# The first expert stage opens with gathers that read the resident index table; weights are asked for first, the embedding and the dummy send come behind the first tiles

## Chip, cores and metric

One core of a Trainium2 chip. The metric is the device time of one execution of the program in microseconds (us). Engines: TensorE (PE), VectorE (DVE), ScalarE (ACT), GpSimd (POOL) and SyncE (SP), whose part here is to issue transfers. Each has a program of its own, and they meet in semaphores.

## The reference, cut to what matters

```
def _moe_ref(x, modality_id, w_gate, modality_bias, w1, w2):
    logits = x @ w_gate + modality_bias[modality_id]
    e_idx = np.argmax(logits, axis=1)
    gate_w = softmax(logits)[np.arange(N), e_idx]
    for e in range(E):
        mask = e_idx == e
        if not mask.any():
            continue
        out[mask] = gate_w[mask, None] * (np.maximum(x[mask] @ w1[e], 0.0) @ w2[e])

def reference(...):
    x = _attn_ref(x, v, pos_emb, w1, w2).reshape(B * S, D)   # FFT convolution, times x
    x = _moe_ref(x, ...)                                      # first experts
    return _moe2_ref(x, expert_emb, tau, w1, w2)              # logits = xn @ en.T / tau, second experts
```

There are N = 22912 rows of D = 128, E = 8 experts and F = 1024 hidden values, all in float32. `xn` and `en` are the rows of `x` and of the expert embedding, each divided by its norm. With the inputs given, the first experts get 22094, 7 and 811 rows, and five get none; all eight of the second layer get rows.

## The kernel before, in words

Four stages follow each other: the convolution, the first routing, the first experts and the second experts. The diff touches the third, `routed_experts`, and one size of the second.

**What the routing leaves.** It writes a table `k.where` into on-chip memory: 128 partitions by 4 columns (`TA`) for each tile of 512 rows (`T`). An entry is the row number of the attention result that stands there. Every expert's rows are padded to whole tiles, and the pads point at row 0. It also leaves a plan (`k.plans[0]`): the number of tile at which each section (one expert) starts and ends, and its expert. Here there are 47 tiles in three sections: tiles 0 to 43, tile 44, tiles 45 and 46. Every engine walks the sections in the same way (`sections`, L1303), and reads their numbers with `value_load`; `enter` is what it does on entering one, `body(g)` what it does for tile g.

**One tile.** POOL gathers it from memory in four indirect transfers into the one buffer `x`, by the one index buffer `at` (`gather`, L1767). PE turns it (`turn`, L1464), ACT and DVE split it into a rounded part and a rest, and PE makes 8 chunks of the hidden layer (`up`: three products each) and adds them up (`down`: three products each). ACT applies the relu and rounds (`hidden`, L1556), DVE makes the rest (L1659). In the middle of tile g, PE turns the result of tile g-1 back (`send_back`), with the expert embedding in the same product (`to_rows`), so that the second routing of tile g-1 is done beside: ACT squares the rows (`rows`), POOL takes the root (`norms`, L1777), DVE computes logits, gate and place (`factor` to `place`), and POOL sends the rows to memory in four indirect transfers (`send`, L1760). Tile -1 doesn't exist: its dummy values go nowhere, since their index is out of bounds.

**Order of the transfers.** `body(g)` of POOL begins with the gather for tile g+2, then sends tile g-1 with the root of tile g-1's successor in between. PE turns tile g+1 in the middle of `body(g)`, after four `up`. SP fills `at` for the next gather once the last one has landed (`load_at`, L1433). Two gathers and the dummy send stand ahead of the loop on POOL (L1782 to L1788).

**Weights.** `w_raw` holds one expert's raw weights, of 512 KB each for w1 and w2 (`load_weights`, L1426). ACT and DVE split them into `w_hi` and `w_lo`, which there are twice. On entering section s, SP waits until the split of section s's own weights is done, asks for those of section s+1, and then walks the section's tiles with `load_at`. On entering section s, ACT and DVE split the weights of section s+1 before the section's first tile (`enter`, L1587 and L1710).

**The opening.** SP waits for the memsets of DVE (`zeroed`), loads the embedding, tau and the first `at`, then the weights of section 0. ACT squares the embedding, waits until PE has turned it, and only then splits the weights. PE turns the embedding before tile 0.

Of the kernel before, what the change touches and what calls it, by code (L numbers as in the profile page):

```python
# [12 lines left out]
U32 = mybir.dt.uint32  # L13
# [8 lines left out]
NE = 8  # L22
# [29 lines left out]
HEIGHT = LEAST + NE * CAP  # L52
PITCH = 160
TMAX = (N + NE * (T - 1)) // T
NHI = TA * (TMAX + 2)
NWG = 104
LANES = 2
ROUND = 1.5 * 2.0 ** 23
# [1280 lines left out]
def routed_experts(ctx, nc, io, k, work, block, src, dst):  # L1339
# [11 lines left out]
    def sem(n):  # L1351
        return ctx.enter_context(nc.semaphore(f"moe_{n}"))
# [24 lines left out]
    w_hi_done = sem("w_hi_done")  # L1377
    w_ready = sem("w_ready")
    zeroed = sem("zeroed")
    emb_sq = sem("emb_sq")  # L1380
    emb_root = sem("emb_root")
    emb_unit = sem("emb_unit")
# [36 lines left out]

    @block.sync  # L1420
    def _(sp):
        sp.wait_ge(zeroed, 1)
        sp.dma_start(emb[0:NE, :], io["expert_emb"]).then_inc(setup_in, 16)
        sp.dma_start(itau[:], io["tau"].to_broadcast([128, 1])).then_inc(setup_in, 16)

        def load_weights(s):  # L1426
            e = sp.value_load(plan[0:1, bass.ds(s + EXPERTS, 1)], min_val=0, max_val=NE - 1)
            sp.dma_start(w_raw[:, 0, :], io["moe_w1"][bass.ds(e, 1)].rearrange("e d f -> d (e f)")
                         ).then_inc(w_in[0], 16)
            sp.dma_start(w_raw[:, 1, :], io["moe_w2"][bass.ds(e, 1)].rearrange("e p f -> p (e f)")  # L1430
                         ).then_inc(w_in[1], 16)

        def load_at(g):  # L1433

            sp.wait_ge(x_in, g * XN)
            at_g = sp.snap(sp.to_reg(g * TA), min_val=0, max_val=NHI - TA)
            sp.dma_start(at[:], k.where[:, bass.ds(at_g, TA)]).then_inc(at_in, 16)

        sp.dma_start(at[:], k.where[:, 0:TA]).then_inc(at_in, 16)
        load_weights(0)  # L1440

        def enter(s, q, start, end):

            after = sp.value_load(plan[0:1, bass.ds(s + (ENDS + 2), 1)], min_val=0, max_val=MAXT)
            with sp.If(end < after):
                sp.wait_ge(w_ready, s * 2 + 2)
                load_weights(s + 1)
            with sp.Fori(start, end) as g:
                load_at(g + 1)

        sections(sp, plan, enter, None)
        g = total(sp, plan)
        load_at(g + 1)
        first.sync_total = g

    @block.tensor
    def _(pe):
        pe.sem_inc(xt_done, 1)
        pe.sem_inc(dn_done, HC)
        pe.wait_ge(emb_unit, 1)  # L1460
        nc.tensor.transpose(pback[:, 0, 0:128], emb[:], k.identity[:]).then_inc(emb_turned, 1)
        pe.wait_ge(emb_ready, 1)

        def turn(n):  # L1464

            pe.wait_ge(x_in, n * XN)
            for a in range(TA):
                mm = nc.tensor.transpose(px[:, a * 128:(a + 1) * 128], x[:, a, 0:D], k.identity[:])  # L1468
            mm.then_inc(xt_done, 1)

        def up(g, q, c):

            pe.wait_ge(hlo_done, g * HC + (HC + c - 3))
            w = slice(c * 128, (c + 1) * 128)
            products(nc, pe, ph[c % 4][:], w_hi[q][:, 0, w], w_lo[q][:, 0, w], x_hi[:], x_lo[:], True, True,
                     (xlo_done, g + 1) if c == 0 else None).then_inc(up_done, 1)

        def down(g, q, c):

            pe.wait_ge(hhi_done, g * HC + (c + 1))  # L1480
            w = slice(c * 128, (c + 1) * 128)
            products(nc, pe, po[:], w_hi[q][:, 1, w], w_lo[q][:, 1, w], h_hi[c][:], h_lo[c][:], c == 0, c == HC - 1,
                     (hlo_done, g * HC + (HC + c + 1))).then_inc(dn_done, 1)

        def send_back(g):

            pe.wait_ge(ot_done, g + 1)
            pe.wait_ge(o_done, g + 1)
            pe.wait_ge(placed, g + 1)
            for a in range(TA):  # L1490
                mm = nc.tensor.matmul(pgroups[:, a // 2, a % 2, :], oT[:, a * 128:(a + 1) * 128], to_rows[:],  # L1491
                                      start=True, stop=True)
            mm.then_inc(back_done, 1)

        def send_rank(g):

            pe.wait_ge(oh_done, g + 1)
            pe.wait_ge(o_done, g + 2)
            r.rank(nc, k, prank).then_inc(rank_done, 1)

        turn(1)

        def body(g, q, s, start):
            pe.wait_ge(w_ready, s * 2 + 1)
            pe.wait_ge(xhi_done, g + 1)
            for c in range(4):
                up(g, q, c)
            send_back(g)
            turn(g + 2)
            pe.wait_ge(w_ready, s * 2 + 2)  # L1510
            down(g, q, 0)
            for c in range(4, HC):
                up(g, q, c)
                down(g, q, c - 3)
            down(g, q, HC - 3)
            send_rank(g)
            down(g, q, HC - 2)
            down(g, q, HC - 1)

        sections(pe, plan, None, body)  # L1520
        g = total(pe, plan)
        send_back(g)
        first.tensor_total = g
        first.send_rank = lambda: send_rank(g)

    @block.scalar
    def _(act):
        act.wait_ge(setup_in, 32)
        nc.scalar.activation(sq[:, 0, :], emb[:], ACT.Square, accum_out=emb_ss[:]).then_inc(emb_sq, 1)
        act.wait_ge(emb_turned, 1)  # L1530
        nc.scalar.activation(to_rows[:, 0:D], k.identity[:], ACT.Copy)
        nc.scalar.activation(to_rows[:, D:W], pback[:, 0, 0:NE], ACT.Copy).then_inc(emb_ready, 1)
        act.wait_ge(zeroed, 1)
        act.sem_inc(ot_done, 1)
        act.sem_inc(out_done, 1)
# [57 lines left out]
        split_weights(1, 0, 0)  # L1593
        turn(1)
        numbers_on(1, True)

        def body(g, q, s, start):
            for c in range(HC):
# [18 lines left out]
    @block.vector  # L1617
    def _(dve):
        ch = Chain(dve, chain)
        ch.step(nc.vector.memset(oT[:], 0.0))  # L1620
        ch.step(nc.vector.memset(out[:], 0.0))
        ch.step(nc.vector.memset(idx[:], BIG))
        ch.step(nc.vector.memset(meta_b[:], 0.0))
        ch.step(nc.vector.memset(r.oh[:], 0.0))
        ch.step(nc.vector.memset(emb[:], 0.0))
        ch.step(nc.vector.memset(half[:], 0.5))
        ch.settle()
        nc.vector.memset(meta_b[:, :, 0:1], float(BIG)).then_inc(zeroed, 1)
        dve.sem_inc(x_free, 1)
        dve.sem_inc(o_done, 1)  # L1630
        dve.sem_inc(hlo_done, HC)
        dve.sem_inc(placed, 1)
# [20 lines left out]

        def numbers_on(n):

            dve.wait_ge(x_free, n + 1)
            nc.vector.tensor_copy(meta_a[:], meta_c[:]).then_inc(numbered, 1)

        def hidden(g, c):  # L1659
# [96 lines left out]
    @block.gpsimd  # L1756
    def _(pool):
        last_row = pool.to_reg(HEIGHT - 1)

        def send(lo=0, hi=TA):  # L1760

            for a in range(lo, hi):
                pool.indirect_dma_start(dst, bass.IndirectOffsetOnAxis(ap=idx[:, a:a + 1].bitcast(U32), axis=0),  # L1763
                                        out[:, a, 0:ROW], None, bounds_check=last_row, oob_is_err=False
                                        ).then_inc(sent, 16)

        def gather(n):  # L1767

            pool.wait_ge(at_in, n * 16)
            pool.wait_ge(x_free, n)  # L1770
            pool.sem_inc(gathering, 1)
            for a in range(TA):
                pool.indirect_dma_start(x[:, a, :], None, src,  # L1773
                                        bass.IndirectOffsetOnAxis(ap=at[:, a:a + 1].bitcast(U32), axis=0),
                                        bounds_check=NB * 128, oob_is_err=False).then_inc(x_in, 16)

        def norms(g):  # L1777

            pool.wait_ge(ss_done, g + 1)
            nc.gpsimd.tensor_tensor(out=norm[:], in0=ss[:], in1=half[:], op=ALU.pow).then_inc(norm_done, 1)  # L1780

        gather(1)  # L1782
        pool.wait_ge(emb_sq, 1)
        nc.gpsimd.tensor_tensor(out=emb_ss[:], in0=emb_ss[:], in1=half[:, 0:1], op=ALU.pow).then_inc(emb_root, 1)
        pool.wait_ge(zeroed, 1)
        send()
        gather(2)
        norms(0)  # L1788

        def body(g, q, s, start):  # L1790
            gather(g + 3)
            pool.wait_ge(placed, g + 2)
            pool.wait_ge(out_done, g + 2)
            pool.sem_inc(issued, 1)
            send(0, TA - 1)
            norms(g + 1)
            send(TA - 1, TA)

        sections(pool, plan, None, body)
        g = total(pool, plan)  # L1800
        pool.wait_ge(placed, g + 2)
        pool.wait_ge(out_done, g + 2)
        pool.sem_inc(issued, 1)
        send()

        def landed():

            pool.wait_ge(x_in, g * XN + (2 * XN))
            pool.wait_ge(sent, g * (16 * TA) + 2 * 16 * TA)
            pool.sem_inc(issued, 1)  # L1810

        first.landed = landed
# [402 lines left out]
```

## Time and profile before

| | |
|---|---|
| median of 3 runs | 1989.72 us (1987.98 to 1990.98) |
| the profiled execution's own time | 1991.85 us |
| its span | 1990.1 us, 37156 instructions |
| mean granted clock of TensorE | 0.966 of full speed |
| PE busy | 1843.1 us, 93% of the span |
| DVE, ACT, POOL busy | 1474.9 us (74%), 1186.0 us (60%), 907.3 us (46%) |

The page divides the span into 40 slices of 49.75 us each; the opening of the first expert stage, at 738 us, lies at the end of the fifteenth. A chain of waits follows the work that ended last back in time; a timeline lists instructions by their start. "L" and a number is a line of the kernel.

### The profile page before, as it was taken

What the parts mean: (1) busy time and instruction counts of PE and PEld (TensorE: products, weight loads), DVE (VectorE), ACT (ScalarE), POOL (GpSimd) and SP (SyncE); (2) the same over time, 40 slices, a digit from 0 to 9 for tenths busy, and PEclk for the clock granted to TensorE, in tenths of its full rate; (3) what the DMA queues carried; (4) which work ended last, traced back from release to release, by engine and by line L of the source; (5) the groups of instructions that cost most, each with busy time, mean ns of one, the idle gap of its engine ahead of it and who ended that gap; (6) DMA issues with size and microseconds to landing.
All of it is one profiled execution on the core that took longest, in us unless ns stands there. A gap on an engine that the chain in (4) does not pass through costs nothing.

```text
span 1990.1 us, 37156 instructions
## 1 busy us (share of the span) xinstructions
PE 1843.1 (93%) x10045; PEld 1465.2 (74%) x10046; DVE 1474.9 (74%) x3255; ACT 1186.0 (60%) x2458; POOL 907.3 (46%) x877
## 2 busy tenths in 40 slices
PE   8999999999938667999999999987999999999996
PEld 5777776677718555888888888866788888788785
DVE  4658999999943785776777677666677777777775
ACT  1785555555513245777777777765566666666664
POOL 1446555555400005777777777765333333333333
PEclk9999999999978798999999999998999999999998
DMA  2003455555549501111111111133211121121211
GB/s 88 1 9 97 108 125 122 122 123 125 108 61 243 80 18 54 48 48 46 47 48 48 45 48 48 45 66 70 80 48 43 45 63 44 43 82 48 80 60 49
DMA packets 233511, 138.07 MB, mean 69 GB/s; under 512 B 142312, under 2 KB 221234, under 8 KB 233314
## 3 DMA queue, kind: packets, MB, share of 16 engines
q1 hardware_dynamic: 209618, 96.51, 20.6%
q0 software_dynamic: 21952, 39.76, 7.0%
q10 hardware_dynamic: 1872, 0.93, 0.2%
q8 instruction: 38, 0.62, 0.1%
q14 instruction: 31, 0.25, 0.0%
HBM read 96.17 MB, written 43.09 MB: 70 GB/s over the span
## 4 chain that ended last, share of the span: by engine, by line
PE 54%; issue 3%; DMA 2%; POOL 1%; DVE 1%; SPq 1%; ACT 1%; POOLq 0%; DVEq 0%; ACTq 0%
PE moe_ph L1326 8%; PE moe_po L1326 8%; PE moe_po L1330 8%; PE moe_ph L1330 8%; PE moe_ph L1327 8%; PE moe_po L1327 8%; PE moe_pback L1491 2%; PE moe_pback L1944 1%; PE moe_px L1922 1%; PE moe_px L1468 1%; DMA moe_x<-attention,moe_at 1%; POOL rows L1763 0%; POOL moe_x L1773 0%; DMA moe_w_raw<-in_moe_w 0%; DMA moe_at<-k_where 0%
## 5 line engine op out<-in xcount | busy, mean ns | idle before, releaser
L2128 POOL DMA_INDIRECT out<-moe_o,moe_idx x196 | 193.2, 986 | 396.0 <-DVE moe_o L2072 347.8
L2062 DVE SCALAR_TENSOR_TENSOR moe_h_lo<-moe_ph,moe_h_hi 128x512 fp32r<-128x512 f32 x384 | 260.2, 689 | 135.5 <-ACT moe_h_hi L2001 128.2
L1326 PE MATMUL moe_ph<-moe_x_hi,moe_w_hi 128*128 128x512 f32 x760 | 310.5, 409 | 18.2 <-issue 13.3
L1326 PE MATMUL moe_po<-moe_h_hi,moe_w_hi 128*128 128x512 f32 x760 | 307.0, 404 | 1.5 <-ACT moe_h_hi L2001 1.5
L2001 ACT ACTIVATE moe_h_hi<-moe_ph 128x512 fp32r<-128x512 f32 x384 | 230.0, 599 | 120.6 <-PE moe_ph L1330 112.6
L1330 PE MATMUL moe_po<-moe_h_lo,moe_w_hi 128*128 128x512 f32 x760 | 299.1, 394 | 1.5 <-DVE moe_h_lo L1662 1.3
L1330 PE MATMUL moe_ph<-moe_x_lo,moe_w_hi 128*128 128x512 f32 x760 | 299.6, 394 | 0.0
L1327 PE MATMUL moe_ph<-moe_x_hi,moe_w_lo 128*128 128x512 f32 x760 | 299.6, 394 | 0.0
L1327 PE MATMUL moe_po<-moe_h_hi,moe_w_lo 128*128 128x512 f32 x760 | 298.1, 392 | 0.0
L1773 POOL DMA_INDIRECT moe_x<-attention,moe_at x196 | 199.1, 1016 | 212.3 <-issue 202.9
L1662 DVE SCALAR_TENSOR_TENSOR moe_h_lo<-moe_ph,moe_h_hi 128x512 fp32r<-128x512 f32 x376 | 257.0, 689 | 40.2 <-ACT moe_h_hi L1560 34.3
L1560 ACT ACTIVATE moe_h_hi<-moe_ph 128x512 fp32r<-128x512 f32 x376 | 224.9, 604 | 89.6 <-PE moe_ph L1330 75.4
L1763 POOL DMA_INDIRECT rows<-moe_out,moe_r_idx x196 | 199.9, 1020 | 102.2 <-DVE moe_r_idx L713 56.5
L320 PEld LDWEIGHTS ps<-dft_rows_sb,W 107*119 107x119 f32 x1536 | 172.8, 187 | 19.9 <-issue 19.9
L320 PE MATMUL ps<-dft_rows_sb,W 107*119 107x108 f32 x1536 | 178.1, 270 | 6.7 <-DVE W L450 5.5
L1326 PEld LDWEIGHTS moe_ph<-moe_x_hi,moe_w_hi 128*128 128x128 f32 x760 | 144.6, 190 | 51.2 <-issue 21.4
L1330 PEld LDWEIGHTS moe_po<-moe_h_lo,moe_w_hi 128*128 128x128 f32 x760 | 143.2, 188 | 37.4 <-DVE moe_h_lo L1662 4.2
L1330 PEld LDWEIGHTS moe_ph<-moe_x_lo,moe_w_hi 128*128 128x128 f32 x760 | 144.5, 190 | 31.9 <-DVE moe_x_lo L1651 0.2
L1326 PEld LDWEIGHTS moe_po<-moe_h_hi,moe_w_hi 128*128 128x128 f32 x760 | 143.2, 188 | 28.8 <-ACT moe_h_hi L2001 1.9
L1327 PEld LDWEIGHTS moe_ph<-moe_x_hi,moe_w_lo 128*128 128x128 f32 x760 | 145.1, 191 | 26.1
L1327 PEld LDWEIGHTS moe_po<-moe_h_hi,moe_w_lo 128*128 128x128 f32 x760 | 143.7, 189 | 27.5
L333 PE MATMUL ps<-A,dft_cols_sb 119*109 119x432 f32 x384 | 155.4, 527 | 0.3 <-DVE POOLED L482 0.3
(237 smaller groups left out, 3286.1 us busy)
## 6 DMA issues: line engine op xcount, KB each, us to landing
moe_x<-rows SPq DMA_DIRECT2D x49, 260.0 KB, 2.8
X<-in_x SPq DMA_DIRECT2D x64, 192.5 KB, 5.2
V<-in_v SPq DMA_DIRECT2D x64, 192.5 KB, 4.2
XF<-in_xf SPq DMA_DIRECT2D x64, 192.5 KB, 2.5
moe_w_raw<-in_moe_w SPq DMA_DIRECT2D x24, 512.0 KB, 4.4
r_x<-attention SPq DMA_DIRECT2D x23, 512.0 KB, 4.1
attention<-POOLED SPq DMA_DIRECT2D x48, 220.0 KB
moe_x<-attention,moe_at POOLq DMA_INDIRECT x196, 2.6
```

The source lines that it names most:

```text
L320: mm = nc.tensor.matmul(p[0:KW, a, c * 2 * H1:(c + 1) * 2 * H1], W[g % 2][0:N1, a, c, 0:KW], dft_rows[0:N1, :], start=True, stop=True)
L333: mm = nc.tensor.matmul(p[0:N2, x, 0:F4], dft_cols[0:KW, x * N2:(x + 1) * N2], A[g % 2][0:KW, :, :, x, :].rearrange("p a c f -> p (a c) f" ...
L1326: nc.tensor.matmul(o, hi, m_hi, start=start, stop=False)
L1327: nc.tensor.matmul(o, lo, m_hi, start=False, stop=False)
L1330: return nc.tensor.matmul(o, hi, m_lo, start=False, stop=stop)
L1560: nc.scalar.activation(h_hi[c][:], ph[c % 4][:], ACT.Relu).then_inc(hhi_done, 1)
L1662: nc.vector.scalar_tensor_tensor(out=h_lo[c][:], in0=ph[c % 4][:], scalar=0.0, in1=h_hi[c][:].bitcast(F32), op0=ALU.max, op1=ALU.subtract) ...
L1763: pool.indirect_dma_start(dst, bass.IndirectOffsetOnAxis(ap=idx[:, a:a + 1].bitcast(U32), axis=0), out[:, a, 0:ROW], None, bounds_check=la ...
L1773: pool.indirect_dma_start(x[:, a, :], None, src, bass.IndirectOffsetOnAxis(ap=at[:, a:a + 1].bitcast(U32), axis=0), bounds_check=NB * 128, ...
L2001: nc.scalar.activation(h_hi[c][:], ph[c % 4][:], ACT.Relu).then_inc(hhi_done, 1)
L2062: nc.vector.scalar_tensor_tensor(out=h_lo[c][:], in0=ph[c % 4][:], scalar=0.0, in1=h_hi[c][:].bitcast(F32), op0=ALU.max, op1=ALU.subtract) ...
L2128: pool.indirect_dma_start(dst, bass.IndirectOffsetOnAxis(ap=idx[:, a:a + 1].bitcast(U32), axis=0), o[:, a, :], None, bounds_check=last_row ...
```

## The change

- SP no longer waits before its first request: the weights of section 0 are asked for first, then, after a memset of the embedding's tile alone (`emb_zeroed`), the embedding, tau, and the index columns of tile 2.
- POOL's first two gathers take their indices from `k.where` itself. The root of the embedding stands between them, the root of tile 0's predecessor and the dummy send behind them. The gather in `body(g)` is still for tile g+2.
- SP's loop reads the index columns of tile g+3, once the gather for tile g+2 has landed (`load_at(g + 3)`; before: `load_at(g + 1)`, once the gather for tile g had landed). The last load behind the loop is gone.
- PE turns tile 0 first, then the embedding, and ACT copies the turned embedding after splitting the weights and tile 0.
- DVE no longer gives `x_free` a first count of its own; the waits on it count one less. DVE's memsets of `half` and `emb` come first.
- The table has four columns more.

```diff
-NHI = TA * (TMAX + 2)
+NHI = TA * (TMAX + 3)
@@ SP
-        sp.wait_ge(zeroed, 1)
-        sp.dma_start(emb[0:NE, :], io["expert_emb"]).then_inc(setup_in, 16)
-        sp.dma_start(itau[:], io["tau"].to_broadcast([128, 1])).then_inc(setup_in, 16)
-        sp.dma_start(at[:], k.where[:, 0:TA]).then_inc(at_in, 16)
         load_weights(0)
+        sp.wait_ge(emb_zeroed, 1)
+        sp.dma_start(emb[0:NE, :], io["expert_emb"]).then_inc(setup_in, 16)
+        sp.dma_start(itau[:], io["tau"].to_broadcast([128, 1])).then_inc(setup_in, 16)
+        sp.dma_start(at[:], k.where[:, 2 * TA:3 * TA]).then_inc(at_in, 16)
@@ SP, enter
             with sp.Fori(start, end) as g:
-                load_at(g + 1)
+                load_at(g + 3)
-        g = total(sp, plan)
-        load_at(g + 1)
@@ PE
-        pe.wait_ge(emb_unit, 1)
-        nc.tensor.transpose(pback[:, 0, 0:128], emb[:], k.identity[:]).then_inc(emb_turned, 1)
-        pe.wait_ge(emb_ready, 1)
         turn(1)
+        pe.wait_ge(emb_unit, 1)
+        nc.tensor.transpose(pback[:, 0, 0:128], emb[:], k.identity[:]).then_inc(emb_turned, 1)
+        pe.wait_ge(emb_ready, 1)
@@ ACT
-        act.wait_ge(emb_turned, 1)
         nc.scalar.activation(to_rows[:, 0:D], k.identity[:], ACT.Copy)
-        nc.scalar.activation(to_rows[:, D:W], pback[:, 0, 0:NE], ACT.Copy).then_inc(emb_ready, 1)
         act.wait_ge(zeroed, 1)
...
         split_weights(1, 0, 0)
         turn(1)
         numbers_on(1, True)
+        act.wait_ge(emb_turned, 1)
+        nc.scalar.activation(to_rows[:, D:W], pback[:, 0, 0:NE], ACT.Copy).then_inc(emb_ready, 1)
@@ POOL
+        def gather(g):
+            pool.wait_ge(at_in, g * 16 + 16)
+            pool.wait_ge(x_free, g + 2)
+            pool.sem_inc(gathering, 1)
+            gather_by(at)
...
-        gather(1)
+        gather_by(k.where[:, 0:TA])
         pool.wait_ge(emb_sq, 1)
         nc.gpsimd.tensor_tensor(out=emb_ss[:], ...).then_inc(emb_root, 1)
+        pool.wait_ge(x_free, 1)
+        gather_by(k.where[:, TA:2 * TA])
+        norms(0)
         pool.wait_ge(zeroed, 1)
         send()
-        gather(2)
-        norms(0)
         def body(g, q, s, start):
-            gather(g + 3)
+            gather(g)
```

## Rows read from the trace of the kernel before

**Rows 1.** The page, busy time and share of the span.
```profile
PE 1843.1 (93%) x10045; PEld 1465.2 (74%) x10046; DVE 1474.9 (74%) x3255; ACT 1186.0 (60%) x2458; POOL 907.3 (46%) x877
```

**Rows 2.** Timeline of PE, 735 to 800 us: start us, us, engine, line, operation, idle time before.
```profile
783.24 0.60 PE L1468 MATMUL moe_px<-k_identity,moe_x 128*128 128x128 f32 x4
...
795.78 0.60 PE L1468 MATMUL moe_px<-k_identity,moe_x 128*128 128x128 f32 x4
```

**Rows 3.** Timeline of SP's queue, 708 to 790 us.
```profile
742.73 0.36 SPq L1428 DMA_DIRECT2D moe_w_raw<-in_moe_w  x1
...
755.77 0.35 SPq L1428 DMA_DIRECT2D moe_w_raw<-in_moe_w  x1
```

**Rows 4.** SP's reads of the plan, line 1427: count, ns min/median/max, first and last start.
```profile
L1427 SPq TENSOR_LOAD <-k_plan x3: 267/272/739, 741.5 to 1304.9; - x3
```

**Rows 5.** Chain of waits, 737 to 786 us: start us, us, what.
```profile
757.00 4.27 DMA moe_at<-k_where
...
766.14 2.46 DMA moe_x<-attention,moe_at
```

**Rows 6.** Timeline of ACT, 708 to 790 us.
```profile
742.95 0.31 ACT L1529 ACTIVATE moe_sq<-moe_emb 128x128 f32<-128x128 f32 x1 [7.45 <-DMA moe_itau<-in_tau]
...
751.22 0.31 ACT L1531 ACTIVATE moe_to_rows<-k_identity 128x128 f32<-128x128 f32 x1 [7.87 <-PE moe_pback L1461]
...
751.50 1.99 ACT L1542 ACTIVATE moe_w_hi<-moe_w_raw 128x1024 fp32r<-128x1024 f32 x2
...
759.83 1.06 ACT L1542 ACTIVATE moe_w_hi<-moe_w_raw 128x1024 fp32r<-128x1024 f32 x1 [5.75 <-DMA moe_w_raw<-in_moe_w]
...
765.27 0.25 ACT L1568 ACTIVATION_READ_ACCUMULATOR moe_sq<-moe_pback,moe_meta_b 128x1 f32 x1
```

**Rows 7.** Timeline of DVE, 708 to 790 us.
```profile
738.67 0.48 DVE L1620 MEMSET moe_oT<- 128x512 f32 x1 [0.69 <-PEq L900]
...
752.58 2.36 DVE L1645 TENSOR_TENSOR moe_w_lo<-moe_w_raw,moe_w_hi 128x1024 fp32r<-128x1024 f32 x2 [1.92 <-ACT moe_w_hi L1542]
```

**Rows 8.** Timeline of PE, the opening.
```profile
754.85 0.79 PE L1326 MATMUL moe_ph<-moe_x_hi,moe_w_hi 128*128 128x512 f32 x1 [2.08 <-ACT moe_x_hi L1554]
...
768.65 1.12 PE L1468 MATMUL moe_px<-k_identity,moe_x 128*128 128x128 f32 x4 [7.79 <-DMA moe_x<-attention,moe_at]
```

**Rows 9.** Timeline of POOL, 708 to 790 us.
```profile
752.73 1.93 POOL L1763 DMA_INDIRECT rows<-moe_out,moe_r_idx  x1 [0.30 <-issue]
...
762.17 1.05 POOL L1773 DMA_INDIRECT moe_x<-attention,moe_at  x1 [6.22 <-DMA moe_at<-k_where]
...
767.16 1.05 POOL L1780 TENSOR_TENSOR moe_norm<-moe_ss,moe_half 128x4 f32<-128x4 f32 x1
```

**Rows 10.** Windows: stretch, its us, busy us of PE, PEld, DVE, ACT, POOL, granted clock, DMA.
```profile
766.00:767.00 1.00, 0.00 (x0) 0.00 (x0) 0.00 (x0) 0.65 (x4) 0.86 (x1) 0.57 0.26 81
...
772.00:773.00 1.00, 1.00 (x4) 0.71 (x4) 0.01 (x1) 0.60 (x1) 0.69 (x2) 0.52 0.00 0
```

**Rows 11.** SP's loads of index columns, line 1437, 1290 to 1305 us and 1320 to 1335 us.
```profile
L1437 SPq DMA_DIRECT2D moe_at<-k_where x1: 496/496/496, 1301.8 to 1301.8; - x1
...
L1437 SPq DMA_DIRECT2D moe_at<-k_where x1: 510/510/510, 1325.4 to 1325.4; - x1
```

**Rows 12.** Timeline of SP's queue, 1280 to 1400 us.
```profile
1305.58 0.35 SPq L1428 DMA_DIRECT2D moe_w_raw<-in_moe_w  x1
```

**Rows 13.** Chain of waits, 1296 to 1350 us.
```profile
1309.69 6.18 DMA moe_x<-attention,moe_at
```

**Rows 14.** Timelines of ACT and PE at the change to the second section.
```profile
1327.29 2.01 ACT L1542 ACTIVATE moe_w_hi<-moe_w_raw 128x1024 fp32r<-128x1024 f32 x2 [1.62 <-issue]
...
1331.42 0.50 PE L1330 MATMUL moe_po<-moe_h_lo,moe_w_hi 128*128 128x512 f32 x1 [0.85 <-DVE moe_h_lo L1662]
```

**Rows 15.** Timelines of POOL and SP at the end of the stage.
```profile
1367.88 1.01 POOL L1773 DMA_INDIRECT moe_x<-attention,moe_at  x1 [0.30 <-issue]
...
1376.95 0.40 SPq L1874 DMA_DIRECT2D moe_x<-rows  x1
```

More of the change, by code:

```diff
@@ L1379, in routed_experts @@
     zeroed = sem("zeroed")
+    emb_zeroed = sem("emb_zeroed")
     emb_sq = sem("emb_sq")
@@ L1448, in enter @@
             with sp.Fori(start, end) as g:
-                load_at(g + 1)
+                load_at(g + 3)
         sections(sp, plan, enter, None)
-        g = total(sp, plan)
-        load_at(g + 1)
-        first.sync_total = g
+        first.sync_total = total(sp, plan)
     @block.tensor
@@ L1619, in _ @@
         ch = Chain(dve, chain)
+        ch.step(nc.vector.memset(half[:], 0.5))
+        nc.vector.memset(emb[:], 0.0).then_inc(emb_zeroed, 1)
         ch.step(nc.vector.memset(oT[:], 0.0))
@@ L1624, in _ @@
         ch.step(nc.vector.memset(r.oh[:], 0.0))
-        ch.step(nc.vector.memset(emb[:], 0.0))
-        ch.step(nc.vector.memset(half[:], 0.5))
         ch.settle()
         nc.vector.memset(meta_b[:, :, 0:1], float(BIG)).then_inc(zeroed, 1)
-        dve.sem_inc(x_free, 1)
         dve.sem_inc(o_done, 1)
@@ L1654, in numbers_on @@
         def numbers_on(n):
-            dve.wait_ge(x_free, n + 1)
+            dve.wait_ge(x_free, n)
             nc.vector.tensor_copy(meta_a[:], meta_c[:]).then_inc(numbered, 1)
@@ L1765, in send, with gather_by @@
                                         ).then_inc(sent, 16)
[L1767 to L1771, printed above, removed]
+        def gather_by(index):
             for a in range(TA):
                 pool.indirect_dma_start(x[:, a, :], None, src,
-                                        bass.IndirectOffsetOnAxis(ap=at[:, a:a + 1].bitcast(U32), axis=0),
+                                        bass.IndirectOffsetOnAxis(ap=index[:, a:a + 1].bitcast(U32), axis=0),
                                         bounds_check=NB * 128, oob_is_err=False).then_inc(x_in, 16)
+        def gather(g):
[3 more added lines that the diff above has]
+            gather_by(at)
         def norms(g):
```

## The prediction

> **What bounds the kernel now.** I read the page first: PE is busy for 93% of the span [rows 1], so a microsecond is won where PE stands still. Then I read the timelines of all engines around the opening of the first expert stage. In full swing PE turns one tile every 12.54 us (783.24 to 795.78) [rows 2], and no other engine sets that pace. In the opening PE makes its first product at 754.85, stops at 760.86, and takes up work at 768.65 with the turn of tile 1, after 7.79 us of waiting for its gather [rows 8]. The chain of waits says why: that gather waits for an index load, which stands behind the second weights on SP's queue and takes 4.27 us [rows 5]. Beside it runs a second chain: ACT does not split the first weights until PE has turned the embedding (7.87 us of idle time before 751.22, then the splits at 751.50) [rows 6]. Last I followed the changed loop on SP to the places where a section changes. That is where the diff costs something.
>
> **Part 1, the opening.** I work out where PE turns tile 2, at 783.24 before [rows 2], since from there on both kernels run alike.
>
> - SP is free at about 738.5, when the stage opens (DVE's first memset is at 738.67 [rows 7]). Reading the plan and issuing took 1.2 us (741.5 [rows 4] to 742.73 [rows 3]). The weights are thus asked for at 739.75 instead of 742.73.
> - The embedding and tau now go out behind the weights. No row of before shows them there; the nearest is the small index load behind the second weights: landed at 761.27 [rows 5], 5.5 us after the first weight issue at 755.77 [rows 3]. So tau lands at 739.75 + 5.5, about 745.3. The bound below is the first weights alone, 4.1 us after issue (755.77 [rows 3] to 759.83 [rows 6]); the bound above is the slowest landing behind weights that I found, 6.18 us [rows 13] from the issue of tau at about 741.0, which gives 747.2. I take 745.3, the row of the same kind.
> - ACT squares the embedding and copies the identity (0.8 us in all, an estimate from 0.31 us a copy [rows 6]) and splits from 746.1, against 751.50: 5.4 earlier. DVE ended the rests at 754.94 [rows 7]; the embedding's four small steps now stand ahead of them, hidden but for 0.1 us. The weights are ready at 749.6: 5.3 us earlier.
> - Everything behind that moves by 5.3 us: SP's request for the second weights (755.77 [rows 3]), ACT's splits of them (759.83), the relus, and the squares, which ended at 765.52 [rows 6], now 760.2. The first gather and PE's turn of the embedding don't stand in this chain. The first gather starts 0.9 us after its release (761.27 to 762.17 [rows 5, 9]), so at 739.4, and its four parts, at 1.32 us a part (762.17 to 766.14 [rows 5, 9]) and 2.46 us of landing [rows 5], end at about 746. The second gather waits for ACT's read of tile 0, at 749, starts at 749.9 and has landed at 756.3.
> - PE's first product followed ACT's copy of the embedding by 3.2 us (751.6 to 754.85 [rows 6, 8]); that copy now comes at 749, so the product at 752.2. After 6.0 us of products (754.85 to 760.86) PE turns tile 1 at 758.2 without a wait, 10.4 us earlier than 768.65 [rows 8], and without the fall of its clock, which had gone to 0.57 at 766 and was at 0.52 at 772 [rows 10]. It then wants tile 2 at 758.2 + 12.54 = 770.8.
> - Tile 2 isn't there. Its gather now stands behind the root (1.05 us [rows 9]) and the dummy send on POOL: 760.2 + 1.2 + 0.2 = 761.6 for the first of four sends, 5.2 us of sends to 766.8, then about 1 us until the gather starts (0.3 if the loop's reads of the plan are hidden, 1.9 if not), then 3.97 + 2.46 us [rows 5, 9]. That is 774.3. One send of before took 1.93 us, not 1.0 [rows 9]; if this is that send's own price, it adds 0.9.
>
> The turn of tile 2 comes at 774.4 against 783.24: **8.8 us earlier**, between 7.9 and 9.6 by these bounds, and with tau's landing between 6.9 and 11. PE's new stall is 3.6 us. It stays once: the next tile lands at about 786.2, and PE wants it at 774.4 + 12.54 = 786.9.
>
> **Part 2, the change of section.** SP now loads indices two tiles further ahead in the same loop, and each load waits for the gather before it. It therefore leaves the first section only when tile 45 has landed (its index load: 1325.4), not tile 43 (1301.8) [rows 11]: 23.6 us later. The request for the third section's weights stands behind that loop: 1305.58 [rows 12] becomes 1329.2. ACT splits these weights on entering the second section, at 1327.29 [rows 14], ahead of every relu of tile 44. Before, the 16 us between landing and split covered the load; that cover is gone.
>
> Something comes back. The load collided with the gather of tile 44, which took 6.18 us to land [rows 13] where 2.46 is usual [rows 5]. Without it PE and the next gather come earlier, by nothing or by up to 3.7 us; I take 0.9, since POOL's sends stand between. So: request 1328.3, first half landed at 1332.4 (4.1 us), second at 1333.6 (5.3 us, a little under the index load's 5.5), its split done at 1334.7 (1.05 us), relus from there instead of from 1329.3 [rows 14]: 5.4 us later. PE's product that waits for the first rest goes from 1331.42 [rows 14] to 1336.6: **5.2 us later**, between 3.5 and 7. PE stands still for about 7 us by then. In the opening its clock had fallen to the lower level 5 to 6 us after it stopped, and was there until 772.9, 4.3 us after it took up work again [rows 8, 10]. So some seven products run at 0.43 instead of 0.23 us: 1.4 us, between 0 and 2. Part 2 costs 6.6 us. The other changes of section have no weights behind them.
>
> The Trainium skill ("DMA: Bandwidth & Descriptors", Queues, rings and completion order) says that a queue's descriptors are consumed in ring order on each DMA engine, and that a semaphore's count lands only after every earlier write of that engine, across its queues. The index load of 4.27 us behind the weights [rows 5] agrees. By it tau lands no earlier than the weights, against the bound of 4.1 us above, and the gather of tile 44 gets back what the collision took.
>
> **Part 3, the end of the stage.** SP's last index load now waits for the last gather, whose last part starts at 1367.88; with up to 6.18 us to land [rows 13, 15] and 2 to 3 us of plan reads it would be past at 1376 to 1377, and its next request was at 1376.95 [rows 15]. 0 to 0.7 us; I take 0. Four more columns to clear, and DVE's shorter count, cost nothing: they stand beside PE's work. So does the wait for the embedding alone (`emb_zeroed`): DVE has done it by about 739.1, SP asks for the embedding at 740.6.
>
> **Sum.** -8.8 + 6.6 = -2.2 us. The profiled execution's own time is 1991.85, its span 1990.1; the sum gives 1989.65 for it. It stands 2.1 us above the median of 1989.72, and the same difference from the median gives **1987.5**.
>
> **Rivals.** A measurement of this kernel can tell about 0.2%, 4 us, from no change.
>
> - **The opening is bound by PE, not by POOL.** If the root and the dummy send come out earlier than I think, PE turns tile 2 at 770.8, 12.5 us earlier: 1989.72 - 12.5 + 6.6 = 1983.8. For it: POOL is idle from 755 to 760. Against: the send can't start before ACT's squares, which hang on the second weights.
> - **The section change is free.** If SP leaves its loop in time, the whole 8.8 us stay: 1980.9. For it: only one load of weights lies there. Against: rows 11 and 14 leave 1.9 us between tile 45's landing and ACT's split, and a landing alone takes 5.3.
> - **The section change costs more than the opening gives (the slower side).** Place: ACT's splits of the third section's weights. If the load there takes 1.9 us longer (half of what the collided gather lost, 6.18 against 2.46), if PE's clock is low for the full 4.3 us, and SP's last wait shows too, the price is 5.2 + 1.9 + 2.0 + 0.7 = 9.8 us: 1989.72 - 8.8 + 9.8 = 1990.7. It decides as soon as part 2 costs over 8.8 us. For it: PE's low clock after idle time. Against: the load of before landed in 4.1 us beside a gather.
> - **The change doesn't do what it says in the opening.** If tau and the embedding come late behind weights and gather, so that ACT's splits don't move, only part 2 is left: 1996.3. Against: even the upper bound of tau's landing, 747.2, leaves 3.4 us.
>
> **Chances.** Forecast 0.50; PE-bound opening 0.12; free section change 0.10; costlier section change 0.22; no gain in the opening 0.06. Of the forecast's own cases an eighth lies beyond -4 us. Faster by over 0.2%: 0.10 + 0.11 + 0.06 = 0.27. Slower by over 0.2%: 0.06 + 0.02 = 0.08. The rest, 0.65, is within. The forecast's own range is 1984.5 to 1990; to hold 8 in 10 it goes from 1983.2 to 1991.2.
>
> **What would show it.** In the profile of the changed kernel: ACT's first split near 746 and ready weights near 750; PE's turn of tile 1 without a wait; a wait of 3 to 4 us of PE for the gather at the turn of tile 2, 36 us after the stage opens, not 45. At the second section: SP's weight request 3 us after the index load for tile 46, ACT waiting for `moe_w_raw` for some 7 us, DVE's rest and PE behind it, and a low clock after. I am wrong if ACT finds the weights there, or if PE doesn't stand still at tile 2.

## The result, and the profile after

| | before | after |
|---|---|---|
| median | 1989.78 us of 12 runs (1987.98 to 1991.31) | 1985.55 us of 12 runs (1983.53 to 1989.57) |
| ratio | | 0.998, interval [0.9972, 0.9989] |
| the profiled execution's own time, span | 1991.85, 1990.1 | 1984.12, 1982.3 |
| mean granted clock | 0.966 | 0.970 |

The changed kernel takes 4.2 us less; by the interval of the ratio 2.2 to 5.6. I predicted 1987.5 (1983.2 to 1991.2), 2.2 us less.

The page's busy shares barely show it: all are what they were in per cent. PE has 6 us less of busy time, at the same count of instructions [rows 1]:

```profile
PE 1836.9 (93%) x10045; PEld 1459.3 (74%) x10046; DVE 1475.7 (74%) x3255; ACT 1185.4 (60%) x2458; POOL 907.5 (46%) x877
```

**A common zero.** The two executions differ ahead of the changed code already. The last thing that the routing does is DVE's cast into the table. Timelines of DVE, the kernel before and then the changed one (start us, us, engine, line, operation, idle time before):

```profile
737.61 0.37 DVE L1270 CAST k_where<-r_psx 128x208 int32<-128x208 f32 x1 [1.75 <-PE r_psx L1061]
```

```profile
735.28 0.38 DVE L1270 CAST k_where<-r_psx 128x208 int32<-128x208 f32 x1 [1.75 <-PE r_psx L1061]
```

In nine profiled executions of eight kernels it came anywhere between 735.3 and 738.0, and the kernel before, the only one without the four columns more, lies among the others; so I take this as chance and not the change. From here on, "+" times count from each execution's own cast, and where traces are compared, it is by these.

**The opening.** Timeline of ACT: tau lands, the split follows (before at 742.95 and 751.50 [rows 6], which is +5.3 and +13.9).

```profile
742.92 0.31 ACT L1526 ACTIVATE moe_sq<-moe_emb 128x128 f32<-128x128 f32 x1 [9.75 <-DMA moe_itau<-in_tau]
...
743.43 1.99 ACT L1537 ACTIVATE moe_w_hi<-moe_w_raw 128x1024 fp32r<-128x1024 f32 x2
```

Timeline of PE: the first product, then the turns of tiles 1, 2 and 3 (before [rows 2, 8]).

```profile
749.24 0.79 PE L1326 MATMUL moe_ph<-moe_x_hi,moe_w_hi 128*128 128x512 f32 x1 [3.96 <-issue]
...
754.51 0.60 PE L1462 MATMUL moe_px<-k_identity,moe_x 128*128 128x128 f32 x4
...
770.96 0.66 PE L1462 MATMUL moe_px<-k_identity,moe_x 128*128 128x128 f32 x4 [2.11 <-DMA moe_x<-attention,moe_at]
...
783.94 0.60 PE L1462 MATMUL moe_px<-k_identity,moe_x 128*128 128x128 f32 x4
```

Tile 2 is turned at +35.68 instead of +45.63: 9.95 us earlier. The stop of 7.79 us is gone, and a new one of 2.11 us stands at tile 2. What released it is on POOL (before [rows 9]):

```profile
757.93 1.04 POOL L1780 TENSOR_TENSOR moe_norm<-moe_ss,moe_half 128x4 f32<-128x4 f32 x1 [5.85 <-ACT moe_sq L1563]
759.16 1.05 POOL L1759 DMA_INDIRECT rows<-moe_out,moe_r_idx  x1 [0.19 <-issue]
...
763.09 0.98 POOL L1759 DMA_INDIRECT rows<-moe_out,moe_r_idx  x1 [0.30 <-issue]
764.37 1.05 POOL L1766 DMA_INDIRECT moe_x<-attention,moe_at  x1 [0.30 <-issue]
```

POOL stands idle for 5.85 us, takes the root, and only then works through four dummy sends (759.16 to 764.37, 5.2 us). The gather that PE waits for stands behind them.

**The change of section.** Timelines of SP, ACT and PE (columns as above), before in [rows 12, 14]:

```profile
1316.79 0.34 SPq L1425 DMA_DIRECT2D moe_w_raw<-in_moe_w  x1
```

```profile
1320.54 1.06 ACT L1537 ACTIVATE moe_w_hi<-moe_w_raw 128x1024 fp32r<-128x1024 f32 x1 [8.51 <-DMA moe_w_raw<-in_moe_w]
```

```profile
1323.41 0.79 PE L1326 MATMUL moe_po<-moe_h_hi,moe_w_hi 128*128 128x512 f32 x1 [6.83 <-ACT moe_h_hi L1555]
1324.78 0.79 PE L1330 MATMUL moe_po<-moe_h_lo,moe_w_hi 128*128 128x512 f32 x1 [0.15 <-DVE moe_h_lo L1658]
...
1336.28 0.49 PE L1326 MATMUL moe_ph<-moe_x_hi,moe_w_hi 128*128 128x512 f32 x1 [1.09 <-issue]
```

SP asks for the third section's weights at +581.51 instead of +567.97. PE runs 9.5 us ahead by then, so against PE the request has lost 23 us. ACT waits 8.51 us for them, PE 6.83 us for ACT. The two products above take 0.79 us each instead of 0.50, and the windows (stretch, its us, busy us of PE, PEld, DVE, ACT, POOL, granted clock, DMA share, GB/s) show why:

```profile
1323.00:1325.00 2.00, 1.44 (x3) 0.72 (x4) 2.00 (x3) 2.00 (x6) 0.00 (x0) 0.50 0.01 4
1325.00:1327.00 2.00, 2.00 (x5) 1.60 (x6) 1.52 (x3) 2.00 (x12) 0.70 (x1) 0.50 0.00 0
1327.00:1329.00 2.00, 2.00 (x6) 1.53 (x5) 1.40 (x6) 0.93 (x4) 1.50 (x3) 0.50 0.00 0
1329.00:1331.00 2.00, 2.00 (x9) 1.58 (x9) 1.22 (x5) 0.73 (x2) 1.69 (x2) 0.92 0.24 70
```

The clock is at its lower level, 1.2 GHz, until about 1329.

### The profile page after: what moved, and what is told of

The parts are those of the page before. It is cut to its first block, busy times and chain, and to the rows that moved or that the text cites. A ratio compares the mean times of both kernels' runs of the same rounds, so it can differ in the third digit from the quotient of the medians.

```text
span 1982.3 us, 37149 instructions
## 1 busy us (share of the span) xinstructions
PE 1836.9 (93%) x10045; PEld 1459.3 (74%) x10046; DVE 1475.7 (74%) x3255; ACT 1185.4 (60%) x2458; POOL 907.5 (46%) x877
## 4 chain that ended last, share of the span: by engine, by line
PE 53%; issue 3%; POOL 2%; DMA 2%; SPq 1%; ACT 1%; DVE 1%; POOLq 0%; DVEq 0%; ACTq 0%
PE moe_ph L1326 8%; PE moe_po L1326 8%; PE moe_po L1330 8%; PE moe_ph L1330 8%; PE moe_ph L1327 8%; PE moe_po L1327 8%; PE moe_pback L1485 2%; PE moe_pback L1945 1%; POOL moe_x L1766 1%; PE moe_px L1923 1%; PE moe_px L1462 1%; DMA moe_w_raw<-in_moe_w 1%; POOL rows L1759 1%; DMA moe_x<-attention,moe_at 0%; ACT moe_sq L1563 0%
## 5 line engine op out<-in xcount | busy, mean ns | idle before, releaser
L1766 POOL DMA_INDIRECT moe_x<-attention,moe_at x188 | 191.2, 1017 | 57.6 <-issue 57.6
L1326 PEld LDWEIGHTS moe_po<-moe_h_hi,moe_w_hi 128*128 128x128 f32 x760 | 143.5, 189 | 36.9 <-ACT moe_h_hi L1555 7.2
L1327 PEld LDWEIGHTS moe_ph<-moe_x_hi,moe_w_lo 128*128 128x128 f32 x760 | 144.5, 190 | 26.2
```

The source lines that it names most:

```text
L1326: nc.tensor.matmul(o, hi, m_hi, start=start, stop=False)
L1327: nc.tensor.matmul(o, lo, m_hi, start=False, stop=False)
L1766: pool.indirect_dma_start(x[:, a, :], None, src, bass.IndirectOffsetOnAxis(ap=index[:, a:a + 1].bitcast(U32), axis=0), bounds_check=NB * 1 ...
```

## The experiments

My theory: the opening gives some 10 us, and SP's loop takes most of it back, since it looks two tiles further ahead and holds the third section's weights. The table holds what was read from PE's timeline in every kernel, counted from the cast. "Product 3" is the third product that PE makes behind the split of the third section's weights (at 1331.42 in [rows 14]), "section 3" the first product of the third section, and "next stage" the first turn of the stage behind. Each row's marks come from one profiled execution, its median and ratio from all its runs.

| kernel | tile 2 | tile 3 | product 3 | section 3 | next stage | median us, ratio to before |
|---|---|---|---|---|---|---|
| before | 45.63 | 58.17 | 593.81 | 603.98 | 642.27 | 1989.78 |
| changed | 35.68 | 48.66 | 589.50 | 601.00 | 637.87 | 1985.55, [0.9972, 0.9989] |
| changed, again | 35.74 | 49.80 | 591.15 | 602.47 | 639.72 | 1987.06, [0.9974, 0.9992] |
| loop alone | 45.84 | 58.37 | 599.67 | 610.11 | 647.58 | 1994.87, [1.0011, 1.0031] |
| changed, short loop | 35.60 | 49.78 | 585.27 | 595.44 | 634.28 | 1980.36, [0.9936, 0.9963] |
| table gathers alone, short loop | 34.36 | 46.90 | 582.24 | 592.43 | 629.73 | 1976.29, [0.9917, 0.9945] |
| changed, early dummy send | 33.39 | 45.92 | 586.89 | 598.61 | 635.75 | 1982.69, [0.9946, 0.9973] |
| short loop, early dummy send | 33.58 | 46.11 | 581.87 | 592.05 | 630.54 | 1976.03, [0.9918, 0.9945] |
| the same, weights unchained | 32.55 | 45.08 | 580.58 | 590.75 | 629.22 | 1977.20, [0.9918, 0.9945] |

The kernel before, beside these groups of runs, had medians of 1990.82 (19 runs; rows three to six) and 1990.79 us (9 runs; the last three).

### The changed kernel again

> The changed kernel once more, beside the experiments of this group, so that they have a pair on the same chip. Both theories: the same ratio to the kernel before as the first time, 0.998 (0.9972 to 0.9989), about 1985.6 us. The profiled execution stood 2.43 us ahead of the one before when the first expert stage opened (DVE's first memset at 736.24 against 738.67), in code that the change does not touch. If this is chance of one execution, the memset comes anywhere from 736 to 739 here; if the four columns more in the table or another layout make it, it comes near 736.2 again.

The ratio is 0.9983 and came as expected. The cast stood at 736.18, between the others, which fits chance. Something else showed. PE's stop at tile 2 took 2.38 us, hardly more than the first time (2.11), but here the clock fell behind it, and tile 3 came 1.1 us later. PE's timeline and windows of this execution:

```profile
771.92 1.12 PE L1462 MATMUL moe_px<-k_identity,moe_x 128*128 128x128 f32 x4 [2.38 <-DMA moe_x<-attention,moe_at]
```

```profile
771.00:772.00 1.00, 0.08 (x1) 0.09 (x2) 0.00 (x0) 1.00 (x6) 0.69 (x2) 0.87 0.08 28
772.00:773.00 1.00, 1.00 (x5) 1.00 (x6) 0.00 (x0) 0.21 (x2) 0.72 (x1) 0.50 0.02 1
...
774.00:775.00 1.00, 1.00 (x4) 0.71 (x4) 0.00 (x0) 0.00 (x0) 0.98 (x2) 0.50 0.02 1
```

In the first execution the granted clock stays at 1.00 in the same place:

```profile
772.00:773.00 1.00, 1.00 (x6) 0.84 (x5) 0.00 (x0) 0.00 (x0) 0.70 (x2) 1.00 0.10 3
```

So one kernel has two outcomes here, 1.1 us apart.

### SP's loop: undone in the changed kernel, and alone in the kernel before

On the changed kernel:

```diff
             with sp.Fori(start, end) as g:
-                load_at(g + 3)
+                with sp.If(g > 1):
+                    load_at(g + 1)
         sections(sp, plan, enter, None)
-        first.sync_total = total(sp, plan)
+        g = total(sp, plan)
+        load_at(g + 1)
+        load_at(g + 2)
+        first.sync_total = g
```

> The changed kernel with one thing undone: SP's loop asks for the index columns of tile g+1 again (from the third tile on, since the first two gathers read the table), and the last two loads come behind the loop. SP then leaves the first section when tile 43 has landed. Theory (the loop that looks two tiles further ahead delays the third section's weights and takes back most of what the opening gives): SP's weight request at the section change comes some 24 us earlier relative to PE, ACT does not wait for moe_w_raw there, PE does not stand still at tile 44, and the kernel takes 5 to 7 us less than the changed one, 1979 to 1981 us. Rival (the section change costs nothing; the opening itself gives only 2 to 4 us, or the rest is lost elsewhere, as at the end of the stage): the same time as the changed kernel, 1985 to 1986 us.

The other way round, on the kernel before:

```diff
+            with sp.If(start < 1):
+                load_at(1)
+                load_at(2)
             with sp.Fori(start, end) as g:
-                load_at(g + 1)
+                load_at(g + 3)
...
-        g = total(sp, plan)
-        load_at(g + 1)
-        first.sync_total = g
+        first.sync_total = total(sp, plan)
```

> The kernel before with the changed loop alone: SP asks for the columns of tile g+3 in the loop, with those of tiles 1 and 2 ahead of it in the first section only, behind the second weights. The opening is as before. Theory: the third section's weights are asked for one gather too late, ACT waits 7 to 9 us for moe_w_raw at tile 44, and the kernel takes 5 to 7 us more than before, 1995 to 1997 us. Rival (section change free): 1989.8 us, as before. Second rival (the stall costs more where the opening has not moved PE against the gathers): over 1998 us.

Both came out by the theory's mechanism, and the rivals are ruled out. With the short loop the kernel takes 6.7 us less than the changed one beside it. The loop alone makes the kernel before 4.1 us slower (2.2 to 6.2), a little less than the 5 to 7 that I expected; in its one trace the next stage comes 5.3 us later. ACT's timelines, short loop first, then the loop alone:

```profile
1319.16 2.00 ACT L1541 ACTIVATE moe_w_hi<-moe_w_raw 128x1024 fp32r<-128x1024 f32 x2 [1.62 <-issue]
```

```profile
1330.95 1.06 ACT L1543 ACTIVATE moe_w_hi<-moe_w_raw 128x1024 fp32r<-128x1024 f32 x1 [8.92 <-DMA moe_w_raw<-in_moe_w]
```

The table gives the price without the opening in it. From tile 3 to product 3 the four kernels with the short loop and the one before take 535.3 to 535.8 us, the four executions with the long loop 540.8 to 541.4: 5.5 us. From product 3 to section 3 it is 10.2 against 11.3 to 11.7 us (10.4 in the loop alone): up to 1.5 us for the low clock. In the loop alone the clock was back 3.7 us after PE had taken up work, in the other three 5.6 to 6.4 us after. From section 3 to the next stage the long loop is faster, 36.9 to 37.5 against 38.3 to 38.8 us in four of the five others. In those five PE stops for 1.9 us in front of section 3, and for 1.1 us with the long loop; why the stop is shorter there was not followed. Behind the longer stop the clock fell in four executions of five (the fifth, the table gathers alone, took 37.3 us), behind the shorter one in none of four. The kernel before at 1343:

```profile
1343.00:1345.00 2.00, 2.00 (x6) 1.52 (x6) 0.73 (x2) 1.14 (x3) 1.48 (x2) 0.50 0.05 1
```

One more trace of the loop stands at tile 44. With the short loop the third section's weights are loaded while tile 44 is gathered, and PE waits 1.2 to 1.7 us for that gather at its turn. The kernel before:

```profile
1315.91 0.66 PE L1468 MATMUL moe_px<-k_identity,moe_x 128*128 128x128 f32 x4 [1.50 <-DMA moe_x<-attention,moe_at]
```

With the long loop that load comes later, PE waits 0.4 us at most, and turns tile 44 1.2 to 1.9 us earlier against tile 3 (518.3 to 518.7 us behind it, against 519.9 to 520.3). It gains nothing by that: it then only waits longer for the weights, whose request lies where the loop puts it.

### The table gathers alone

On the kernel before (with the short loop above):

```diff
-        sp.dma_start(at[:], k.where[:, 0:TA]).then_inc(at_in, 16)
+        sp.dma_start(at[:], k.where[:, 2 * TA:3 * TA]).then_inc(at_in, 16)
@@ POOL
-        gather(1)
+        gather_by(k.where[:, 0:TA])
...
         send()
-        gather(2)
+        pool.wait_ge(x_free, 2)
+        gather_by(k.where[:, TA:2 * TA])
         norms(0)
```

Embedding and tau stay ahead of the weights, PE turns the embedding first, and the dummy send stays ahead of the second gather.

> The kernel before with one part of the opening alone: the first two gathers read their indices from the resident table, and SP's first index load is that of tile 2, its loop stays short (columns of tile g+1, from the third tile on). The weights stay behind the embedding and tau, PE turns the embedding first, and the dummy send stays ahead of the second gather. From the traces: PE's first product stays at 754.85, tile 1 is in memory before PE wants it at 760.86, so the stall of 7.79 us goes; tile 2 follows on POOL behind the root at 765.5 to 766.6: 767 + 3.97 + 2.46, at 773.4 instead of 783.24. Theory A (POOL with the root and the sends sets tile 2, so asking for the weights first gives nothing of its own): 8 to 10 us under the kernel before, 1980 to 1982 us, the same as the kernel with the short loop of this group. Theory B (the weights asked for first are what moves the opening): not more than 5 us under the kernel before, 1985 us or more, and 4 to 6 us above the kernel with the short loop.

Neither theory. It gained 14.5 us (10.9 to 16.5), more than A allowed and 4 us more than the whole change with the short loop (in the traces the next stage comes 4.6 us earlier; 1.5 us of it is the clock, which here did not fall at section 3). My expectation held the first product at its old place, and that was false: it came at 749.98, +14.18 instead of +17.24. I had overlooked POOL's queue. In the kernel before, the embedding's root stands behind the first gather, and that gather waits for the index load (`at_in` in the code; the profile names no releaser and calls the time "issue"):

```profile
744.11 1.22 POOL L1773 DMA_INDIRECT moe_x<-attention,moe_at  x1 [143.84 <-issue]
...
749.30 0.59 POOL L1784 TENSOR_TENSOR moe_emb_ss<-moe_emb_ss,moe_half 128x1 f32<-128x1 f32 x1
```

With the table the gather starts at +1.8 instead of +6.5, the root follows at 742.80 (+7.0 instead of +11.7), and the start of ACT's splits moves by as much, 4.7 us; PE's first product moves by 3.1. Timeline of POOL of this experiment:

```profile
742.80 0.59 POOL L1790 TENSOR_TENSOR moe_emb_ss<-moe_emb_ss,moe_half 128x1 f32<-128x1 f32 x1
743.57 1.05 POOL L1765 DMA_INDIRECT rows<-moe_out,moe_r_idx  x1 [0.18 <-issue]
...
759.50 1.05 POOL L1786 TENSOR_TENSOR moe_norm<-moe_ss,moe_half 128x4 f32<-128x4 f32 x1 [4.65 <-ACT moe_sq L1570]
762.85 1.07 POOL L1772 DMA_INDIRECT moe_x<-attention,moe_at  x1 [2.31 <-issue]
```

So the opening moves without the request of the weights in front: one edit, the table, takes away the index load's landing and, through the queue, most of the embedding's delay. The request in front was never run by itself, so what it would give without the table stays open. Here the dummy send lies where POOL has nothing else to do, PE finds tile 2 in memory, and the clock stays up. That made a new theory: the changed kernel loses 3 to 4 us by the place of its dummy send.

### The dummy send ahead of the root

```diff
         gather_by(k.where[:, TA:2 * TA])
-        norms(0)
         pool.wait_ge(zeroed, 1)
         send()
+        norms(0)
```

With the short loop:

> The kernel with the short loop (the changed kernel, SP's look-ahead undone) with one more edit: the four parts of the dummy send stand ahead of the root of tile -1 on POOL, behind the second gather, where POOL stood idle for 5.8 us. Theory (the dummy send between the root and the third gather is what PE waits for at tile 2, and the clock's fall there comes of it): the third gather starts at about 26 us after the table's last cast instead of 28.9, PE turns tile 2 without a wait, no half clock at 36 to 39 us, and tile 3 is turned at 45.5 to 46.5 us instead of 49.8: 3 to 4.5 us under the kernel with the short loop, 1976 to 1977.5 us, and not above the kernel with the table gathers alone (1976.3). Rival (the table gathers alone are better because PE turns the embedding first and the weights come behind it, not because of the dummy send's place): PE still waits at tile 2, 1979 to 1981 us.

With the loop of the changed kernel:

> The changed kernel, its long loop on SP kept, with the dummy send ahead of the root of tile -1. Theory: the two costs add, the stall at tile 2 with its clock goes (3 to 4.5 us) and that at the section change stays (5 to 7 us): 1982 to 1984 us. Rival (each gather now comes earlier against PE, and SP is released with the gathers, so the weights of the third section come earlier too and the second cost shrinks): under 1981 us.

Both as the theory has it. The short loop with the early send takes 1976.03 us, 4.3 less than the short loop alone, which ran in the other group; in the traces tile 3 and the next stage both come 3.7 us earlier. With the long loop it is 1982.69. POOL and PE of the first of the two:

```profile
760.29 1.06 POOL L1784 TENSOR_TENSOR moe_norm<-moe_ss,moe_half 128x4 f32<-128x4 f32 x1
763.67 1.09 POOL L1770 DMA_INDIRECT moe_x<-attention,moe_at  x1 [2.33 <-issue]
```

```profile
771.03 0.60 PE L1466 MATMUL moe_px<-k_identity,moe_x 128*128 128x128 f32 x4
```

The root is not delayed (+22.8, with the short loop alone +22.5), though the idle time ahead of it is now filled with sends. What stands between root and gather, by the code the loop's reads of the plan, now shows as 2.33 us of issue, where it had hidden behind the sends; and the gather still starts at +26.2 instead of +28.9. PE turns tile 2 without a wait. The two costs add: 1976.03 and the 6.7 us of the loop, measured without the early send, make 1982.7. Against the table gathers alone, this kernel turns tile 2 0.8 us earlier: that is all that the rest of the opening (weights in front, embedding behind them) brings once the dummy send is out of the way.

### The first weights freed of the embedding

On the short loop with the early dummy send; the rests of DVE move in the same way:

```diff
@@ PE
         def send_back(g):
+            pe.wait_ge(emb_ready, 1)
...
         nc.tensor.transpose(pback[:, 0, 0:128], emb[:], k.identity[:]).then_inc(emb_turned, 1)
-        pe.wait_ge(emb_ready, 1)
@@ ACT
+        act.wait_ge(w_in[0], 16)
+        nc.scalar.activation(w_hi[0][:, 0, :], w_raw[:, 0, :], ACT.Copy).then_inc(w_hi_done, 1)
+        act.wait_ge(w_in[1], 16)
+        nc.scalar.activation(w_hi[0][:, 1, :], w_raw[:, 1, :], ACT.Copy).then_inc(w_hi_done, 1)
         act.wait_ge(setup_in, 32)
...
-        split_weights(1, 0, 0)
```

> The kernel of this group with the short loop and the early dummy send, with two more edits: ACT and DVE split the first weights as they land, ahead of the embedding's square and scaling, and PE waits for the turned embedding only ahead of its first product with it (send_back), so that its reads of the plan, 3.9 us of 'issue' in front of the first product, start earlier. Theory (the first weights' landing and split bound the start of the products by now): the first product comes 1 to 2 us earlier against the table's last cast, the second weights are asked for about 1 us earlier, and tile 3 is turned about 1 us earlier: 1975 to 1976.5 us. Rival (the plan reads or the second weights' landing, 5 to 6 us behind their request, bound it, and PE's earlier start only becomes a longer wait for the relu, perhaps with a fall of the clock): the same time as the kernel with the early dummy send, within 0.5 us, or 1 us more.

Inconclusive in time, 1977.20 against 1976.03 with equal intervals. The median is 0.7 us above the theory's range and nearer to the rival's "1 us more". In the trace the first product moved by a third of a microsecond (+13.90 instead of +14.23), less than the 1 to 2 us expected, but all marks from tile 2 on stand 1.0 to 1.3 us earlier, as the theory had it for tile 3. A gain of one microsecond is below what these runs can tell, and the two theories stay undecided.

## Why the prediction was right, by its own steps

The sum had two large terms of opposite sign, and both came out near their sizes. The smaller errors cancelled in part.

- **The opening.** Tau was put at 745.3, which is +7.7; it landed at +7.64, the value of the row that I chose between the bounds. The weights were ready at +11.7 (747.0), predicted +12.0; tile 1 turned at +19.2 without a wait, predicted +20.6. PE wanted tile 2 at +33.6, predicted +33.2; that this agrees is luck, since PE took 14.3 us from the turn of tile 1 to there, where I had put the 12.54 of full swing. ACT's last square ended at +22.6, predicted +22.6.
- **Tile 2: -8.8 predicted, -9.95 measured.** The mis-sized term is "about 1 us until the gather starts". The first gather follows the last send by 0.3 us, which the 5.2 us of sends already hold: the reads of the plan were hidden behind POOL's running sends. No send took 1.93 us here, and the stop was 2.1 us instead of 3.6. So the bound, not the middle, was the answer for the part with no row.
- **What I left out of the opening:** that both kernels do not "run alike" from the turn of tile 2, since the new stop may let the clock fall. I charged the fall at the section change but not here. Where it fell (in two of the three executions with this stop) tile 3 came 8.4 us earlier, where not, 9.5. The forecast of 8.8 lies between them, because this omission and the term above have opposite signs.
- **The change of section: +5.2 predicted.** From tile 3 to product 3 it measured 5.2 and 5.7. SP's request lay 532.9 us behind tile 3's turn, predicted 532.5 (1328.3 - 795.78). ACT waited 8.51 us where I said some 7. The 0.9 us for the gather of tile 44 was too small for PE, which gained 1.2 to 1.9 there, but that gain does not reach product 3.
- **The low clock: 1.4 predicted,** 1.33 and 1.15 measured (11.50 and 11.32 against 10.17 us from product 3 to section 3).
- **Not in the sum:** in the third section the kernel before itself runs behind a stop with a low clock. The change shortens that stop, and 1.0 to 1.4 us come back. With it the terms add up to the shift of the next stage's first turn, as differences of the table's columns must: -9.5 + 5.2 + 1.3 - 1.4 = -4.4 in the first execution; -8.4 + 5.7 + 1.2 - 1.0 = -2.5 in the second.
- **The end of the stage**, taken as 0 of a possible 0.7 us: the stop of PE in front of the next stage is 8.34 us against 7.99, 0.35 us longer. It is 8.3 to 8.4 us in the four experiments with the short loop too, so SP's longer look-ahead is not shown to be the cause.

Forecast -2.2, measured -4.2: the two terms that the first trace shows for the difference are the hidden plan reads and the returned clock, each about 1 us; in the second trace the fall of the clock at tile 2 takes one of them back. Of the rivals, PE did not bind the opening (it stood still at tile 2), and the section change was not free. I was wrong in one thing that the forecast did not use, the weight of the parts: I told the opening as a story of weights asked for earlier, and the table gathers alone do more.

The Trainium skill ("DMA: Bandwidth & Descriptors", Queues, rings and completion order) says that a load's count lands only after every earlier write of the same DMA engine. The traces agree where I used it: tau, issued at 738.50 behind the weights, landed 4.4 us later, 0.4 us after their second half; in the experiment with tau ahead of the weights it took 2.6 us, from 738.63 to 741.24:

```profile
741.24 0.31 ACT L1531 ACTIVATE moe_sq<-moe_emb 128x128 f32<-128x128 f32 x1 [7.55 <-DMA moe_itau<-in_tau]
```

**The best version** of these is the short loop with the early dummy send, 0.9931 [0.9918, 0.9945] of before; the table gathers alone with the short loop do the same within the measurement (0.9931 [0.9917, 0.9945]), with fewer edits.

Open: what decides whether the clock falls behind a short stop, and why the stop ahead of section 3 is shorter with the long loop. The median of the table gathers alone lies 14.5 us under before while its next stage comes 12.5 us earlier; the rest is within the interval and was not followed.

## What to carry to other kernels

Walk every queue that an edit touches to its next use at a change of phase: a loop that looks further ahead leaves later, and what stands behind the loop pays, here 5 to 6 us for one request of weights. On an engine that runs in order, look for what waits behind a wait (the root behind the first gather), and put work that nobody needs (the dummy send) into the engine's idle time ahead of a wait, not behind it. Bundled edits hide each other: the change gained 4 us, one of its parts alone, with the loop left short, 14.

## What the hardware did that I had not expected

PE's clock falls behind stops of about 2 us in some executions and not in others, and among stops of 1.9 to 2.4 us the length does not tell which. At tile 2 it stayed at 1.00 behind a stop of 2.11 us and fell to 0.50 behind 2.21 (short loop) and 2.38 us. In front of section 3 it fell behind a stop of 1.92 us (early dummy send) and did not behind 1.93 us (table gathers alone):

```profile
1329.50 0.73 PE L1326 MATMUL moe_ph<-moe_x_hi,moe_w_hi 128*128 128x512 f32 x1 [1.92 <-issue]
```

```profile
1328.23 0.49 PE L1326 MATMUL moe_ph<-moe_x_hi,moe_w_hi 128*128 128x512 f32 x1 [1.93 <-issue]
```

Where the clock fell, the stretch took 1.1 us (tile 2) or 1.0 to 1.5 us (section 3) longer than where it did not, a quarter to a third of what this change brought.
